# Linear attention feeding two layers of matmuls: the level products of a chunk in half-array matmuls, one burst for all four pairs of heads

**Profile.** One profiled execution on the slowest core, in us unless ns is written; L12 is line 12 of the kernel. 1 busy time (PEld: TensorE's weight loads), 2 busy tenths in 40 slices (PEclk: granted clock), 3 DMA queues, 4 the chain that ended last, 5 costly groups with the idle time before them and its releaser, 6 DMA issues.

```text
span 1444.0 us, 24006 instructions
## 1 busy us (share of the span) xinstructions
PE 1384.9 (96%) x9104; PEld 1119.4 (78%) x9104; DVE 763.3 (53%) x1090; ACT 732.2 (51%) x1269; POOL 815.1 (56%) x634
## 2 busy tenths in 40 slices
PE   7599999999989999998999999999999899998998
PEld 5488888888867788886788887778888788887786
DVE  9462736454377727356834437762625632226765
ACT  3443444535367534456643537753446653336786
POOL 5133545454477535467744547844546774557785
PEclk9799999999999999999999999999999999999999
DMA  5335333343423353333334242333332343332231
GB/s 181 117 93 158 89 110 118 101 141 91 144 81 88 103 159 89 101 113 103 91 120 135 83 141 83 88 110 114 88 92 82 87 138 102 103 95 81 80 117 37
DMA packets 84161, 153.33 MB, mean 106 GB/s; under 512 B 11216, under 2 KB 11344, under 8 KB 84048
## 3 DMA queue, kind: packets, MB, share of 16 engines
q1 hardware_dynamic: 83904, 151.80, 35.3%
q10 hardware_dynamic: 144, 0.01, 0.0%
HBM read 142.28 MB, written 4.77 MB: 102 GB/s over the span
## 4 chain that ended last, share of the span: by engine, by line
PE 78%; POOL 9%; DVE 5%; ACT 4%; issue 3%; DMA 0%; SPq 0%; POOLq 0%; ACTq 0%; DVEq 0%
PE ps L1074 36%; PE ps L1100 32%; PE ps L987 4%; POOL h_lo L504 3%; POOL w_split L477 3%; POOL w_split L483 2%; PE ps L983 2%; PE ps L1006 1%; POOL xacc L493 1%; PE ps L1010 1%; DVE turn L877 1%; DVE kA L738 1%; ACT h_hi L661 1%; PE ps L974 1%; ACT turn L648 1%
## 5 line engine op out<-in xcount | busy, mean ns | idle before, releaser
L1074 PE MATMUL ps<-x_hi,w_split 128*128 128x512 f32 x1728 | 598.9, 401 | 30.6 <-POOL w_split L477 21.2
L1100 PE MATMUL ps<-h_hi,w_split 128*128 128x512 f32 x1728 | 581.1, 391 | 2.6 <-POOL h_lo L504 1.5
L477 POOL TENSOR_TENSOR w_split<-wu_raw,w_split 128x512 fp32r<-128x512 f32 x216 | 289.6, 1341 | 369.4 <-ACT w_split L616 369.4
L1074 PEld LDWEIGHTS ps<-x_hi,w_split 128*128 128x128 f32 x1728 | 327.3, 189 | 116.0 <-POOL w_split L477 29.3
L1100 PEld LDWEIGHTS ps<-h_hi,w_split 128*128 128x128 f32 x1728 | 325.5, 188 | 75.5 <-issue 6.3
L483 POOL TENSOR_TENSOR w_split<-wd_raw,w_split 128x512 fp32r<-128x512 f32 x216 | 288.3, 1335 | 115.5 <-ACT w_split L623 115.5
L1074 PE MATMUL ps<-x_lo,w_split 128*128 128x512 f32 x864 | 340.3, 394 | 0.0
L641 ACT ACTIVATE h_hi<-ps 128x512 fp32r<-128x512 f32 x192 | 114.8, 598 | 442.9 <-PE ps L1074 442.6
L1100 PE MATMUL ps<-h_lo,w_split 128*128 128x512 f32 x864 | 336.9, 390 | 0.0
L864 DVE SCALAR_TENSOR_TENSOR h_lo<-ps,h_hi 128x512 fp32r<-128x512 f32 x192 | 133.3, 694 | 382.2 <-ACT h_hi L641 382.1
L1100 PEld LDWEIGHTS ps<-h_lo,w_split 128*128 128x128 f32 x864 | 162.6, 188 | 33.4
(11 more groups left out here) (67 smaller groups left out, 1109.4 us busy)
## 6 DMA issues: line engine op xcount, KB each, us to landing
wu_raw<-w_up SPq DMA_DIRECT2D x216, 256.0 KB, 2.7
wd_raw<-w_dn SPq DMA_DIRECT2D x216, 256.0 KB, 2.8
K<-k_t SPq DMA_DIRECT2D x24, 256.0 KB, 3.5
vN<-v_n SPq DMA_DIRECT2D x24, 256.0 KB, 4.6
p_bc<-p_rows SPq DMA_DIRECT2D x24, 256.0 KB, 3.5
kN<-k_n SPq DMA_DIRECT2D x20, 256.0 KB, 5.5
R<-r_t SPq DMA_DIRECT2D x48, 96.0 KB, 2.3
out<-stage SPq DMA_DIRECT2D x5, 768.0 KB, 4.4
```

The costliest lines, as they stand in the source:

```text
L477: nc.gpsimd.tensor_tensor(w_split[:, n % 2, UP_LO, cols(i)], wu_raw[:, cols(i)], w_split[:, n % 2, UP_HI, cols(i)].bitcast(F32), ALU.subtr ...
L1074: last = nc.tensor.matmul(ps[:, up_bank(t), :], w, x[:, i, :], start=i == 0 and j == 0, stop=i == KT - 1 and j == 2)
L1100: last = nc.tensor.matmul(ps[:, 2 + m, :], w, h[t % HB][:, :], start=first and j == 0, stop=final and j == 2)
```

**Timings so far.**

- time, median of 3 runs: 1445.77 us (1444.57 to 1447.59)
- the profiled execution: time, span: 1445.82 us, 1444.0 us
- TensorE matmuls busy: 1384.9 us (96%), 9104 instructions
- TensorE weight loads busy: 1119.4 us (78%)
- VectorE busy: 763.3 us (53%), 1090 instructions
- ScalarE busy: 732.2 us (51%), 1269 instructions
- GpSimd busy: 815.1 us (56%), 634 instructions
- granted TensorE clock, mean: 0.984 of full speed

**Computes.**

```python
# r, k, v: (4, 8, 768, 48); w, u: (8, 48)
for t in range(S):                                   # attention with a decaying state
    cur = einsum('bhd,bhe->bhde', u * k[t], v[t])
    y[t] = einsum('bhd,bhde->bhe', r[t], state + cur)
    state = w[..., None] * state + einsum('bhd,bhe->bhde', k[t], v[t])
x = y as (B * S, H * D) = (3072, 384)
# first layer: 4 experts, 384 -> 1024 -> 384, p = domain_probs / their sum
x = sum over e of p[:, e] * (relu(x @ w1[e]) @ w2[e])
# second layer: 384 -> 2048 -> 384
h = x @ w_in
out = (h * cos(h)) @ w_out
```

**Modification.** Keys and queries of a pair of heads lie side by side in one tile (`KR`), without the zeros: each head's level product is a matmul of its own over 64 rows of the array, with half as many moving columns, and the two heads' scores go to two banks of PSUM. The four products of (head, half of the chunk) follow one another as quarters of the array. From level 1 on, one burst holds all four pairs of heads of the chunk, in eight bursts for a chunk's levels, two tiles apart or more; values of a pair of groups and their state sums share a burst. One instruction scales the even key columns and the odd query columns of a pair of heads at once, on VectorE for pairs 0 and 2 and on ScalarE for 1 and 3; merges cover all four. One of the two blocks copied from `half` at the end moves from ScalarE to VectorE. Keys and queries come in one load. In the second layer's stages GpSimd does the low parts of the weights before the low part of the gated activation of the tile before. The buffers that chunk 0 had twice are no longer doubled. The diff is cut to its core.

```diff
...
-def burst_at(kind, c, k):
-
-    if kind != "M":
-        return None
-    if c == 0 and k == 0:
-        return (1, 10)
...
+
+LEVEL_SLOT = {1: (0, 0), 4: (0, 1), 6: (1, 1), 8: (2, 1), 10: (3, 1), 13: (4, 1), 15: (5, 1), 17: (6, 1)}
+VALUE_SLOT = {19: 0, 24: 1}
+
+
+def level_at(kind, c, k):
+
+    if kind == "M" and c < NC - 1 and k in LEVEL_SLOT:
+        return (c + 1,) + LEVEL_SLOT[k]
+    return None
+
+
+def values_at(kind, c, k):
+
+    if kind == "M" and c < NC - 1 and k in VALUE_SLOT:
+        return 2 * (c + 1) + VALUE_SLOT[k]
+    return None
+
+
+
...
         x_raw = sb("x_raw", [128, KT, TB])
 
-        K = [sb(f"K{i}", [128, B, C]) for i in range(Q)]
-        R = [sb(f"R{i}", [128, 2, B, C]) for i in range(Q)]
+
+        KR = [sb(f"KR{i}", [128, 2 * TB + HC]) for i in range(Q)]
         kA0 = [sb(f"kA0_{i}", [128, B, C]) for i in range(2)]
         kB0 = [sb(f"kB0_{i}", [128, B, C]) for i in range(2)]
         kN0 = [sb(f"kN0_{i}", [128, B, C]) for i in range(2)]
         vN0 = [sb(f"vN0_{i}", [128, B, C]) for i in range(2)]
...
+        def level_bank(d, i, par, p=1):
+
+            if d == 0:
+                return ((5, 6) if p == 0 else (7, 2), (3, 4), (5, 6), (7, 2), (3, 4), (5, 6), (0, 1))[i][par]
+            return ((5, 6) if p == 0 else (7, 5), (6, 7), (5, 6), (7, 5), (6, 7), (5, 6), (6, 7))[i][par]
...
+        def even_keys_odd_queries(q, b):
+
+            both = KR[q][:, 0:2 * (TB + b)].rearrange("p (z m) -> p z m", z=2)[:, :, 0:TB]
+            return both.rearrange("p z (n t i) -> p z n t i", t=2, i=b)[:, :, :, 0, :]
+
+        def odd_queries(q, b):
+            return KR[q][:, TB:2 * TB].rearrange("p (n t i) -> p n t i", t=2, i=b)[:, :, 1, :]
 
         def flat(t):
             return t[:, :, :].rearrange("p a c -> p (a c)")
...
@@ -528,15 +507,19 @@
             for t in range(TILES):
                 kind, c, k, before = TILE[t]
                 n, k4 = divmod(t, FT)
-                if t and TILE[t - 1][0] == "G":
-                    gated_low(t - 1)
                 if kind == "M":
+                    if k == 0 and before == "G":
+                        gated_low(t - 1)
                     if k in (11, 19, 27) and k > 11:
                         add_expert(E * c + k // 8 - 1)
                     if 1 <= c <= NC - 1 and k in ((6, 7, 8) if c == 1 else (1, 2, 3)):
                         x2_low(c - 1, k - (6 if c == 1 else 1))
-                    if c + 1 < NC - 1 and k % 16 in (4, 6):
-                        scale_kn(2 * (c + 1) + k // 16, (k % 16 - 4) // 2)
+                    if c + 1 < NC - 1 and k in (5, 7, 22):
+                        if k == 22:
+                            scale_kn(2 * (c + 1) + 1, 0)
+                            scale_kn(2 * (c + 1) + 1, 1)
+                        else:
+                            scale_kn(2 * (c + 1), (k - 5) // 2)
                 if k == 3 and t > 3 and TILE[t - 4][0] == "M":
                     add_expert(E * TILE[t - 4][1] + E - 1)
                 if k4 < PW and n + 1 < NU:
...
             gated_low(TILES - 1)
 
         @block.scalar
         def _(act):
             act.dma_start(wu_sb[:, :, :], wu).then_inc(wu_in, 16)
 
-            def update_r(P, i):
-                q = 2 * (P % 2)
-                act.wait_ge(lv, lv_n(P, i, 0))
-                if i == 0:
-                    act.wait_ge(r_in[q], 32 * (P // 2 + 1))
-                else:
-                    act.wait_ge(r_upd[0], ru_n(P, i - 1))
-                v = halves(rflat(q), 1 << i, 1)
-                nc.scalar.activation(v, v, ACT.Copy, scale=w_sq[:, i, q:q + 1]).then_inc(r_upd[0], 1)
-
-            def merge(P, i):
-                h, a, b = half(P), a_sb(P), 1 << i
-                act.wait_ge(lv, lv_n(P, i, 1))
-                src = ps[:, level_bank(P, i), :]
+            def update_kr(d, i, p):
+                q = 2 * p + 1
+                act.wait_ge(lv, lv_n(d, i, p))
+                if i:
+                    act.wait_ge(kr_act, kr_n(d, i - 1, p))
+                v = kr_rows(q, i)
+                nc.scalar.activation(v, v, ACT.Copy, scale=w_sq[:, i, q:q + 1]).then_inc(kr_act, 1)
...
                     return
-                if P >= 2:
-                    act.wait_ge(pv, 2 * P)
-                scores = src.rearrange("p (x h i) -> p x h i", h=2, i=HC)
-                dst = a[0:HC, :, HC:C].rearrange("p (x e h) i -> p x e h i", e=2, h=2)
+                if d:
+                    act.wait_ge(pv, 4 * d)
+                scores = src.rearrange("p u (x i) -> p u x i", i=HC)
+                dst = a_sb[0:HC, :, HC:C].rearrange("p (u x e) i -> p u x e i", u=2, e=2)
                 for e in range(2):
-                    nc.scalar.activation(dst[:, :, e, :, :], scores[e * HC:(e + 1) * HC, :, :, :],
+                    nc.scalar.activation(dst[:, :, :, e, :], scores[e * HC:(e + 1) * HC, :, 0:GX // 2, :],
                                          ACT.Copy).then_inc(m_act, 1)
-                act.wait_ge(m_act, ma_n(P, 5))
-                for j in range(2):
-                    rows = slice(j * HC, (j + 1) * HC)
-                    nc.scalar.activation(a[rows, :, rows], h[rows, :, :], ACT.Copy).then_inc(a_done, 1)
-
-            def after_burst(P, i):
-                if i <= 6:
-                    update_r(P, i)
-                if 4 <= i <= 6:
-                    merge(P, i)
+
+            def copy_half(d):
+                act.wait_ge(m_act, ma_n(d, 5))
+                if d:
+                    act.wait_ge(pv, 4 * d)
+                nc.scalar.activation(a_sb[0:HC, :, 0:HC], half[0:HC, :, :], ACT.Copy).then_inc(a_act, 1)
+
+            def after_level(d, i, p):
+                if i < 6 or d:
...
                                         u2[:, q, :].unsqueeze(1).broadcast_to([128, TB // 2, 2]),
                                         ALU.mult).then_inc(kab, 1)
 
-            def update_k(P, i, gi):
-                q = 2 * (P % 2) + gi
-                dve.wait_ge(lv, lv_n(P, i, gi))
+            def update_kr(d, i, p):
+                q = 2 * p
+                dve.wait_ge(lv, lv_n(d, i, p))
                 if i:
-                    dve.wait_ge(k_upd, ku_n(P, i - 1, gi))
+                    dve.wait_ge(kr_dve, kr_n(d, i - 1, p))
                 else:
-                    dve.wait_ge(kab, 4 * P + 2 * gi + 2)
-                v = halves(flat(K[q]), 1 << i, 0)
-                nc.vector.tensor_scalar(v, v, w_sq[:, i, q:q + 1], None, ALU.mult).then_inc(k_upd, 1)
-
-            def update_r(P, i):
-                q = 2 * (P % 2) + 1
-                dve.wait_ge(lv, lv_n(P, i, 1))
-                if i:
-                    dve.wait_ge(r_upd[1], ru_n(P, i - 1))
-                else:
-                    dve.wait_ge(r_in[q], 32 * (P // 2 + 1))
-                v = halves(rflat(q), 1 << i, 1)
-                nc.vector.tensor_scalar(v, v, w_sq[:, i, q:q + 1], None, ALU.mult).then_inc(r_upd[1], 1)
-
-            def merge(P, i):
+                    dve.wait_ge(kab, 8 * d + 4 * p + 2)
+                v = kr_rows(q, i)
+                nc.vector.tensor_scalar(v, v, w_sq[:, i, q:q + 1], None, ALU.mult).then_inc(kr_dve, 1)
+
+            def merge(d, i, par, p):
                 b = 1 << i
+                dve.wait_ge(lv, lv_n(d, i, p))
+                src = ps[:, level_bank(d, i, par, p), :]
                 if i == 0:
-                    if P >= 2:
-                        dve.wait_ge(a_done, 2 * P)
-                    for gi in range(2):
-                        dve.wait_ge(lv, lv_n(P, 0, gi))
-                        dst = half(P)[:, gi * 2 * B:(gi + 1) * 2 * B, :].rearrange("p x (i s) -> p s x i", s=2)
-                        scores = ps[:, level_bank(P, 0, gi), :].rearrange("p (s x i) -> p s x i", s=2, x=2 * B)
-                        nc.vector.copy_predicated(
...
+                    if c == 0 and k == 1:
+                        new_state(0)
+                        new_state(1)
+                    level = level_at(kind, c, k - 1)
+                    if level:
+                        after_level(*level)
+                    P = values_at(kind, c, k - 1)
+                    if P is not None:
+                        for gi in range(2):
+                            take_y(P, gi)
+                        if P < PAIRS - 2:
+                            new_state(P)
                     relu_low(t)
-                    if c < NC - 1 and k % 16 == 0:
+                    if c < NC - 1 and k in (0, 3):
...
@@ -948,72 +939,96 @@
         def _(pe):
             def keep_warm(times):
                 for _ in range(times):
-                    nc.tensor.matmul(ps[:, 0, :], a_sb0[:, 0, :], a_sb0[:, 0:B, :].rearrange("p a c -> p (a c)"),
+                    nc.tensor.matmul(ps[:, 0, :], a_sb[:, 0, :], a_sb[:, 0:B, :].rearrange("p a c -> p (a c)"),
                                      start=True, stop=True)
 
-            def level(P, i):
-                d, p = divmod(P, 2)
+            def level(d, i, p):
                 b = 1 << i
```

(215 more changed lines are left out.)

171 lines of the change are left out of this document (67 added, 104 removed).

**Outcome.** The edit saved 3.3% of the run time.

The changed kernel takes 1397.18 us (median of 4, 1396.53 to 1399.21), 48.4 us less than the kernel before on the same chip (1445.55); the ratio is 0.9666, with a 95% interval of 0.9649 to 0.9683. The forecast was 1410 us with a range of 1378 to 1434.

What follows compares the result with a forecast made beforehand. TensorE, busy 96% of the span, was taken to bound the kernel. Savings of 20 (level bursts), 4 (values and sums), 6 (ahead of the first tile) and 6 (low weights) sum to 36 us, so 1410 us, range 1378 to 1434.

Steps and rivals of the forecast that it cites:

- 20 us from level bursts: Attention levels: bursts fall from 20 to 16 us a chunk, saving 4 us in each of five chunks, 20 in all.
- 4 from fewer bursts of values and sums: Attention's values and sums: four bursts fewer, saving 4 us more.
- 6 us ahead of the first tile: Ahead of the first tile: fewer VectorE scaling instructions and joined ScalarE merges, 6 us less.
- 6 us from GpSimd's order: TensorE's 21.2 us wait for low weights: part goes, part returns as a wait for h_lo, 6 us less.
- the weight load as what limits four quarters at work: Level bursts: 64 weight columns hold their part some 50 ns; four at once give 13 to 15 ns an instruction.
- The rival: Level bursts: row halves do not overlap, levels cost 30 us a chunk instead of 20, time near 1480 us; slower 0.11.

**Why the prediction was right, and where its terms missed.**

The forecast was 36 us less, 1410 us; measured were 48.4 us less, 1397.2 us. Direction and range held. The sum was made of four terms: 20 us from level bursts and 4 from fewer bursts of values and sums, 6 us ahead of the first tile, 6 us from GpSimd's order. The first two were near in sum, the third had the wrong sign, the last was sized five times too small. The last two missed by 12 us one way and 26 the other, so that the forecast lay no further off is in part luck.

**The main cause: GpSimd's order in the second layer's stages, 30 to 32 us of 48.** With this order alone in the kernel before, the time fell from 1444.7 to 1412.5 us; with the old order put back into the changed kernel it rose from 1397.2 to 1427.5 us. In the second layer GpSimd made the low part of tile t - 1's gated activation first, then the low weights that tile t's turn brings. ScalarE works the other way round: turn, cosine, weights, and then the gated activation's high part. So GpSimd waited for what ScalarE makes last. In the second layer's stage of chunk 0 (387 to 461 us) these waits come to 16.8 us. In the first of them, 5.1 us long, the next weights lay ready for the last 1.1 us; the next, of 2.3 us, held back the three additions of the last expert (4.0 us), whose inputs were ready. From there GpSimd works for 20 us without a pause. It has some 13 us of work for every 16 us of TensorE, so it could not catch up in time: the low weights for the ninth tile were done 37.4 us into the stage, and TensorE stood 2.7 us for them, and 1.7 us more ahead of the thirteenth tile. With ScalarE's own order GpSimd idles 3.4 us less up to there and has one low part of a gated activation less (1.3 us) ahead of these weights. They are done 32.8 us into the stage, 1.3 us before the ninth tile starts, and TensorE's 21.2 us of waits for low weights go to none.

**The term for it, 6 us, failed in two steps.** The first was the claim that part of the wait would return as a wait for the gated low part: it did not (1.5 us before, 1.1 with the new order alone). The down matmuls run three tiles behind, and this slack probably takes the delay; no run changed it. The second was to take the row of waits as the most that the order can cost. The chain of the kernel before, at the stall ahead of the ninth tile (start us, duration us):

```profile
423.51 1.24 POOL w_split L477
424.75 0.04 issue
424.80 3.38 PE ps L1074 x9
428.18 2.60 PE ps L1100 x9
430.78 2.05 PE ps L1074 x9
```

Behind a wait of 2.7 us the granted clock falls (0.72 in the mean from 424 to 430 us), and the next 18 matmuls take 5.98 us instead of 4.08. Wait and slow matmuls together cost nearly 5 us. The same is seen in four of the five stages with such a stall; in the fifth (chunk 2) the clock stayed at full speed behind a wait of 2.8 us, and the stage was 1.4 to 3.0 us shorter than the others. Of the 31 us that these five stages lose, 21 are the waits, about 6 the matmuls at the lower clock, and about 4 lie in tiles around the waits that take 0.1 to 0.5 us longer.

**The bursts: near in sum, 22.3 us against 24.** The forecast took the weight load as what limits four quarters at work, at 13 to 15 ns an instruction. Measured were 15.6 ns, and with 48 weight columns instead of 64 12.3 ns with the moving columns and the count unchanged. The rival was that the two row halves do not overlap; with both heads' products forced onto one row half a burst went from 2.00 to 3.85 us, 30 ns an instruction, and the kernel to 1481.5 us, so they do overlap in the changed kernel. The Trainium skill, TensorEngine Tiling (Array Packing), section Tiling Modes, says that different tiles of the array can load weights and multiply in parallel; the 2.00 us with both row halves against 3.85 us with one agree.

The quarters themselves earn little here. A level for four pairs of heads took 2 x 1.08 us in 64 instructions and takes 2.00 us in 128: twice the instructions at half the price. About half of the gain of a stage, 4.5 us in the first layer's stage of chunk 3, comes from having 10 bursts where there were 20: each costs 0.23 us in the up matmuls behind it, 2.3 us in sum. The two level 6 bursts joined give 1 us, the five joined levels 0.8, and values and sums 0.5, while level 0 loses 0.2. Over the five stages with attention this makes some 15 us from the levels, where 20 were forecast, and 7 from values and sums, where 4 were: two misses that nearly cancel. Joined bursts without the quarters were not tried.

**Ahead of the first tile: wrong sign, +5.7 us against -6.** The forecast counted work (VectorE has fewer instructions there) where the chain was dependence. The first tile starts 5.7 us later in the two traces; further traces of either code put it at 65.2 to 67.1 us against 58.5 and 59.5. Three things differ there.

First: before, bursts of two halves of the heads took turns, and while one half's keys were scaled TensorE worked on the other. With all pairs in one burst each level is burst, scaling, burst: TensorE idles 0.6 to 2.4 us ahead of most of them, and a burst takes 3.7 to 3.9 us while the granted clock is at half speed. The stretches of the kernel before (us; PE, PEld, DVE, ACT, POOL busy, granted clock, DMA share, GB/s) have a clock of 0.86 and 0.83, where the changed kernel has 0.50:

```profile
25.00:30.00 5.00, 4.76 (x100) 4.01 (x98) 5.00 (x13) 3.12 (x5) 1.47 (x2) 0.86 0.22 56
30.00:35.00 5.00, 2.74 (x55) 2.34 (x54) 5.00 (x8) 3.09 (x7) 4.54 (x4) 0.83 0.00 0
```

Second: the values of the first half of the heads started at 44.95 us, while the second half was still being merged; now they wait until ScalarE has merged all, to 51.24 us. TensorE idles as long before them, about 4.1 us, but later (start us, duration us, idle in brackets; first before, then after):

```profile
44.95 3.66 PE L1010 MATMUL ps<-a_sb,vN 128*48 128x128 f32 x32 [4.09 <-ACT a_sb L588]
```

```profile
51.24 5.79 PE L1023 MATMUL ps<-a_sb,vN 128*48 128x128 f32 x64 [4.15 <-ACT a_sb L575]
```

Third: the warming matmuls start at 7.8 us instead of 4.4, since the wait for three clears of GpSimd now includes that of the state, and level 0, with twice the instructions, stops for 1.9 us in the middle for a reason that the profile does not show. By the end of level 1 the changed kernel is already 5.5 us behind (25.3 us against 19.7), and it is 6.2 us behind at the end of level 6.

With a filler matmul behind each level the clock stayed at full speed from 25 to 45 us and the first tile came 2.7 us earlier. With two clears instead of three it came 2.1 us earlier, yet level 1 started no sooner (21.7 us against 21.6), and the gain came from the clock later on. Neither moved the time by more than its spread. With GpSimd's old order in the changed kernel, whose code ahead of the first tile is the same, the clock was at half speed from 22 to 56 us and the first tile came at 67.1. So the lower clock is worth some 2 to 5 us here; how the rest divides is open, and no run kept two chains in turn with the quarters.

**What to carry to other kernels.**

Give an engine that takes several results of another the order in which the other makes them; an in-order queue that waits for the last one first holds back the ready ones, and the stall appears tiles later, on a third engine. Price a stall of TensorE with the slower matmuls that can follow it, not by its row of waits alone. Here the quarters of the array halved the price of an instruction and doubled the count, and what paid was mostly having fewer bursts. Joining independent chains into one burst takes away the overlap between them; that counts where nothing dense stands between the bursts, as ahead of the first tile here.

**What the runs showed of the hardware.**

- Four quarters of 64 x 64 work at the same time with a new set of weights for each instruction: 15.6 ns an instruction with 32 moving columns; 30 ns with one row half; 12.3 ns with 48 weight columns. So the pace goes mostly by the number of weight columns.
- The granted clock can fall although TensorE never idles: with bursts of 4.17 and 4.27 us between dense tiles TensorE was busy for all 44 us from 516 to 560 us, the mean clock was 0.88, and the nine up matmuls behind a burst took 3.48 and 4.14 us instead of 2.27. With bursts of 2.0 us the clock stayed at full speed from 83 to 1393 us.
- Behind a stall of TensorE of 2.6 to 2.8 us the clock fell in four of five cases in the kernel before, and in three of five with GpSimd's old order in the changed kernel (2.5 to 2.8 us); in the others it stayed at full speed.
